# One block for both halves of the program: the engines pass from attention to the router over a semaphore, and the router's tables are made during attention

## What was changed

The two blocks become one. Each engine runs its attention part as a function, increments one semaphore, waits until that semaphore shows all five engines, and goes on with its router part. SyncE no longer waits there for the stores of x; GpSimd waits for them ahead of the first gather instead. The engines wait for their own last results at the end of attention. The router's tables (iotas, constants, the triangular matrix `before`) move to SBUF that lives for the whole program, and GpSimd makes them after its weight splits, during attention; VectorE's memsets in front of the router go with them. The buffer `xt` moves to the start of the arena, and attention's semaphores live to the end of the program.

```diff
-            block = ctx.enter_context(nc.Block())
-            @block.sync
-            def _(sp):
+            def attention_by_sync(sp):
...
-                    sp.wait_ge(s_xst, 16 * TT)
...
+            def attention_by_gpsimd(pool):
...
+                pool.iota(iota_e[:], pattern=[[1, NE]], base=0, channel_multiplier=0, allow_small_or_imprecise_dtypes=True).then_inc(s_tables, 1)
...
+                pool.memset(ones[:], 1.0).then_inc(s_tables, 1)
...
+                pool.tensor_scalar(before[:], rel[:, P:2 * P], 0.0, None, ALU.is_lt).then_inc(s_tables, 1)
...
+                pool.wait_ge(s_tables, 15)
+                pool.wait_ge(s_pool, 2 * len(pieces))
...
+                    act.wait_ge(s_otc, TT)
...
-                            dve.tensor_reduce(L[:, g - 2, :], lgp[:, g % 2].rearrange("p h e -> p e h"), AX.X, ALU.add)
+                            dve.tensor_reduce(L[:, g - 2, :], lgp[:, g % 2].rearrange("p h e -> p e h"), AX.X, ALU.add).then_inc(s_lr, 1)
...
+                    dve.wait_ge(s_lr, TT)
+                    dve.wait_ge(s_xn, TT)
...
             @block.sync
             def _(sp):
+                attention_by_sync(sp)
+                sp.sem_inc(s_half, 1)
+                sp.wait_ge(s_half, 5)
...
             @block.gpsimd
             def _(pool):
-                pool.iota(iota_e[:], pattern=[[1, NE]], base=0, channel_multiplier=0, allow_small_or_imprecise_dtypes=True).then_inc(t_iot, 1)
...
+                attention_by_gpsimd(pool)
+                pool.sem_inc(s_half, 1)
+                pool.wait_ge(s_half, 5)
...
                 def gather(r):
+                    if isinstance(r, int) and r == 0:
+                        pool.wait_ge(s_xst, 16 * TT)
...
             @block.vector
             def _(dve):
+                attention_by_vector(dve)
+                dve.sem_inc(s_half, 1)
+                dve.wait_ge(s_half, 5)
...
-                dve.wait_ge(t_iot, 8)
-                dve.memset(ones[:], 1.0)
-                dve.memset(ones_t[:], 1.0)
...
-                dve.tensor_scalar(before[:], diff, 0.0, None, ALU.is_gt).then_inc(t_tab, 1)
+                dve.sem_inc(t_tab, 1)
...
             @block.tensor
             def _(pe):
+                attention_by_tensor(pe)
+                pe.sem_inc(s_half, 1)
+                pe.wait_ge(s_half, 5)
```

More of the change, by code:

```diff
@@ L68, in attention_moe_mlp @@
         L = sbuf("logits", [P, TT, NE], F32)
+        DIGIT, DIGITS = 5, 6
+        JN = 2 ** DIGIT
+        stepsJ = sbuf("digit_steps", [P, P], I32)
+        first_thr = sbuf("coarse_thresholds", [P, JN], I32)
+        iota_far = sbuf("iota_far", [P, NE], F32)
+        iota_e = sbuf("iota_e", [P, NE], F32)
+        iota_c = sbuf("iota_c", [P, P], F16)
+        who = sbuf("who", [P, TT, 2], BF16)
+        ones = sbuf("ones", [P, P], BF16)
+        before = sbuf("before", [P, P], BF16)
+        ones_t = sbuf("ones_t", [P, TT], F32)
+        edges = sbuf("edges", [P, CT + 1], F32)
+        s_xst = sem("x_rows_stored")
         with ExitStack() as ctx:
-            AR = sbuf("arena", [P, 18600], F32, ctx)
+            AR = sbuf("arena", [P, 17900], F32, ctx)
             used = [0]
@@ L95, in attention_moe_mlp @@
             WIN = 2 * P
-            kT = part(DC * NT * P, True).rearrange("p (c s) -> p c s", c=DC)
+            xt = part(DM, True)
+            kT = part(DC * NT * P).rearrange("p (c s) -> p c s", c=DC)
             V = part(3 * DM).rearrange("p (s m) -> p s m", s=3)
@@ L105, in attention_moe_mlp @@
             PTs = part(4 * 4 * P).rearrange("p (s a k) -> p s a k", s=4, a=2)
-            xt = part(DM)
             OTs = part(DM)
@@ L135, in attention_moe_mlp @@
             psS, psT, psO, psM = ps[0:4], ps[4:6], ps[6], ps[7]
[L139 to L172, removed]
-            block = ctx.enter_context(nc.Block())
+            s_hold = [sem(f"waits_carried_{n}") for n in ("vector", "tensor")]
+            s_par = sem("parameters_loaded")
+            s_wg = sem("gate_weights_loaded")
+            s_iot = sem("iotas_made")
@@ new lines, in attention_moe_mlp @@
+            s_own = sem("vector_own_order")
+            s_ident = sem("identity_ready")
+            s_flag = sem("path_flag_ready")
+            s_const = sem("attention_tables_ready")
+            s_stage = [sem(f"weight_piece_loaded{i}") for i in range(2)]
+            s_pool = sem("pool_own_order")
+            s_ldq = sem("q_loaded")
+            s_ldk = sem("k_loaded")
+            s_ldv = [sem(f"v_loaded{i}") for i in range(3)]
+            s_gv = sem("v_globals_placed")
+            s_zero = sem("pads_zeroed")
@@ new lines, in attention_moe_mlp @@
+            s_qt = sem("q_transposed")
+            s_qe = sem("qT_ready")
+            s_kt = sem("k_transposed")
+            s_ke = sem("kT_ready")
+            s_s = sem("scores_in_psum")
+            s_ttr = sem("scores_biased")
+            s_exp = sem("probs_ready")
+            s_t = sem("probs_transposed")
+            s_ptv = sem("probsT_copied_by_vector")
+            s_pta = sem("probsT_copied_by_scalar")
+            s_gk = sem("k_globals_placed")
+            s_pv = sem("pairs_times_v")
@@ L176, in with_g @@
+            s_otc = sem("heads_out_copied")
+            s_ot = sem("heads_out_transposed")
+            s_xn = sem("x_rows_ready")
+            s_l = sem("head_logits_in_psum")
+            s_lm = sem("head_logits_scaled")
+            s_bown = sem("vector_own_order_by_block")
             def with_g(g):
@@ L184, in attention_moe_mlp @@
             GL = 16
-            s_g = {n: sem(f"general_{n}", ctx) for n in
+            s_tables = sem("router_tables_made")
+            s_lr = sem("logits_summed")
+            s_half = sem("engines_behind_attention")
+            s_g = {n: sem(f"general_{n}") for n in
                    ("load", "vload", "tr", "cp", "s", "biased", "exp", "t", "ptc", "pv", "x", "stored",
@@ L252, in _ @@
                         sp.dma_start(gxr, x_rows[bass.ds(t, 1)].rearrange("a p m -> p (a m)")).then_inc(s_g["rows"], 16)
-            @block.gpsimd
-            def _(pool):
+                    sp.sem_inc(s_xst, 16 * TT)
+            def attention_by_gpsimd(pool):
                 pool.iota(rel[:], pattern=[[-1, 2 * P]], base=P, channel_multiplier=1, allow_small_or_imprecise_dtypes=True).then_inc(s_iot, 1)
@@ L284, in _, with attention_by_scalar @@
                         split(n)
-            @block.scalar
-            def _(act):
+                pool.iota(iota_e[:], pattern=[[1, NE]], base=0, channel_multiplier=0, allow_small_or_imprecise_dtypes=True).then_inc(s_tables, 1)
+                pool.iota(iota_c[:], pattern=[[1, P]], base=0, channel_multiplier=0, allow_small_or_imprecise_dtypes=True).then_inc(s_tables, 1)
+                pool.iota(who[:, :, 0], pattern=[[0, TT]], base=0, channel_multiplier=1, allow_small_or_imprecise_dtypes=True).then_inc(s_tables, 1)
+                pool.iota(who[:, :, 1], pattern=[[1, TT]], base=0, channel_multiplier=0, allow_small_or_imprecise_dtypes=True).then_inc(s_tables, 1)
+                pool.iota(stepsJ[:], pattern=[[1, P]], base=0, channel_multiplier=0).then_inc(s_tables, 1)
+                pool.iota(edges[:], pattern=[[P, CT + 1]], base=0, channel_multiplier=0, allow_small_or_imprecise_dtypes=True).then_inc(s_tables, 1)
+                pool.iota(iota_far[:], pattern=[[1, NE]], base=100, channel_multiplier=0, allow_small_or_imprecise_dtypes=True).then_inc(s_tables, 1)
+                pool.memset(ones[:], 1.0).then_inc(s_tables, 1)
+                pool.memset(ones_t[:], 1.0).then_inc(s_tables, 1)
+                pool.wait_ge(s_iot, 1)
+                pool.tensor_scalar(before[:], rel[:, P:2 * P], 0.0, None, ALU.is_lt).then_inc(s_tables, 1)
+                pool.memset(first_thr[:, 1:2], -0x40000001).then_inc(s_tables, 1)
+                pool.memset(first_thr[:, 2:3], 0).then_inc(s_tables, 1)
+                pool.memset(first_thr[:, 3:4], 0x40000000).then_inc(s_tables, 1)
+                pool.memset(first_thr[:, 0:1], 0x7f7fffff).then_inc(s_tables, 1)
+                pool.memset(first_thr[:, 4:JN], 0x7f7fffff).then_inc(s_tables, 1)
+                pool.wait_ge(s_tables, 15)
+                pool.wait_ge(s_pool, 2 * len(pieces))
+            def attention_by_scalar(act):
                 act.wait_ge(s_iot, 1)
@@ L341, in _, with attention_by_vector @@
                                                accum_out=gst[:, 1:2]).then_inc(s_g["exp"], 1)
-            @block.vector
-            def _(dve):
+                    act.wait_ge(s_g["exp"], NT * H * B)
+            def attention_by_vector(dve):
                 own = [0]
@@ L535, in _, with attention_by_tensor @@
                         dve.tensor_copy(L[:, bass.ds(t, 1), :].rearrange("p a e -> p (a e)"), ps[1][:, 0:NE]).then_inc(s_g["lgc"], 1)
-            @block.tensor
-            def _(pe):
+                    dve.wait_ge(s_g["lgc"], TT + 1)
+            def attention_by_tensor(pe):
                 pe.wait_ge(s_flag, 1)
```

(20 more changed lines are left out.)

## The program it belongs to

```python
# q, k, v: (4, 8, 768, 64); n_global 8, n_local 96; 3072 tokens of width 512; 8 experts, capacity 384
scores = scale * q @ k.T + bias            # masked: global keys, or 0 <= rel < n_local
x = softmax(scores) @ v                    # rows of x: 3072 x 512
logits = x @ w_gate                        # 3072 x 8
order = np.argsort(-logits.flatten())      # greedy: best remaining (token, expert) first
for idx in order:                          # a token goes to one expert, an expert takes 384 tokens
    tok, e = divmod(idx, E)
    if assigned[tok] < 0 and counts[e] < cap:
        assigned[tok] = e; counts[e] += 1
for e in range(E):
    out[assigned == e] = relu(x[assigned == e] @ w1[e]) @ w2[e]
h = out @ w_in
result = (relu(h) + alpha * minimum(h, 0)) @ w_out
```

## Where the time went without the edit

| what | us |
|---|---|
| time, median of 3 runs (lowest to highest) | 1129.58 (1129.44 to 1132.35) |
| the profiled execution's own time | 1130.59 |
| its span in the profile | 1128.8 |
| TensorE matmuls, busy | 1081.6 (96% of the span) |
| VectorE, busy | 649.8 (58%) |
| ScalarE, busy | 464.5 (41%) |
| GpSimd, busy | 463.3 (41%) |

### Profiler output for the unedited kernel

The page is one execution under the profiler, slowest core; times in us unless marked ns, Lnnn a source line. Parts: engine busy times, 40 slices in busy tenths (PEclk is TensorE's granted clock), DMA queues, the critical chain, the costliest instruction groups (busy, mean ns, idle before and its releaser), DMA issues. The chain is left out here.

```text
span 1128.8 us, 23203 instructions
## 1 busy us (share of the span) xinstructions
PE 1081.6 (96%) x8082; PEld 969.9 (86%) x8082; DVE 649.8 (58%) x1831; ACT 464.5 (41%) x1137; POOL 463.3 (41%) x422
## 2 busy tenths in 40 slices
PE   5999999679999999999999999999999999999997
PEld 4888788569988998898889888988998899889986
DVE  6887877574454546454565456545555564545463
ACT  4777777013324332433343343334332433243333
POOL 2766400036225622562354246324631563246224
PEclk9999999659999999999999999999999999999999
DMA  5888654123011401230222023111301130113012
GB/s 125 211 221 213 180 143 108 23 76 94 10 39 47 121 0 37 60 107 0 64 85 55 19 55 102 28 37 46 103 17 37 46 111 9 37 46 121 0 37 74
DMA packets 135618, 83.26 MB, mean 74 GB/s; under 512 B 83920, under 2 KB 118736, under 8 KB 135568
## 3 DMA queue, kind: packets, MB, share of 16 engines
q1 hardware_dynamic: 128928, 60.86, 20.3%
q0 software_dynamic: 6640, 21.76, 6.2%
HBM read 70.02 MB, written 12.58 MB: 73 GB/s over the span
## 5 line engine op out<-in xcount | busy, mean ns | idle before, releaser
L920 POOL TENSOR_TENSOR hT_lo<-g,hT_hi 128x384 fp32r<-128x384 f32 x128 | 138.8, 1084 | 382.9 <-ACT hT_hi L984 382.7
L1252 DVE SCALAR_TENSOR_TENSOR g<-neg,minus_slope,g 128x384 f32<-128x384 f32 x128 | 87.1, 680 | 186.5 <-ACT neg L981 185.5
L1318 PE MATMUL b_bank<-yT_hi,wi_hi 128*128 128x384 f32 x512 | 176.5, 345 | 0.0
L1320 PE MATMUL b_bank<-yT_hi,wi_lo 128*128 128x384 f32 x512 | 172.3, 336 | 0.0
L1319 PE MATMUL b_bank<-yT_lo,wi_hi 128*128 128x384 f32 x512 | 171.8, 336 | 0.0
L1318 PE MATMUL b_bank<-wo_hi,hT_hi 128*128 128x512 f32 x384 | 154.4, 402 | 0.7
L1320 PE MATMUL b_bank<-wo_hi,hT_lo 128*128 128x512 f32 x384 | 151.7, 395 | 0.0
L1319 PE MATMUL b_bank<-wo_lo,hT_hi 128*128 128x512 f32 x384 | 151.3, 394 | 0.0
L984 ACT ACTIVATE hT_hi<-g 128x384 fp32r<-128x384 f32 x128 | 67.2, 525 | 179.0 <-DVE g L1252 179.0
L980 ACT ACTIVATE g<-b_bank 128x384 f32<-128x384 f32 x128 | 62.5, 488 | 166.9 <-PE b_bank L1320 153.8
L1084 DVE TENSOR_TENSOR onehot<-best,digit_thresholds 128x1536 bf16<-128x1536 f32 (+2 forms) x76 | 127.2, 1689 | 1.3
(11 more groups left out here) (188 smaller groups left out, 2113.8 us busy)
## 6 DMA issues: line engine op xcount, KB each, us to landing
w_stage<-in_moe_w_dram SPq DMA_DIRECT2D x134, 256.0 KB, 3.2
arena<-in_q_dram SPq DMA_DIRECT2D x24, 256.0 KB, 3.7
arena<-in_k_dram SPq DMA_DIRECT2D x24, 256.0 KB, 4.5
arena<-in_v_dram SPq DMA_DIRECT2D x24, 256.0 KB, 3.7
x_rows<-arena SPq DMA_DIRECT2D x24, 256.0 KB, 2.8
stage<-in_moe_w_in_dram POOLq DMA_DIRECT2D x16, 256.0 KB, 4.3
stage<-in_moe_w_out_dram POOLq DMA_DIRECT2D x16, 256.0 KB, 4.1
arena<-in_v_dram SPq DMA_DIRECT2D x16, 32.0 KB, 2.7
```

The source lines that it names most:

```text
L920: pool.tensor_tensor(hT[1][:, s % 3, :], g32[:, s % 2, :], hT[0][:, s % 3, :].bitcast(F32), ALU.subtract).then_inc(t_gr, 1)
L1252: dve.scalar_tensor_tensor(g32[:, s % 2, :], neg[:], minus_slope[:, g:g + 1], g32[:, s % 2, :], ALU.mult, ALU.add).then_inc(t_ga, 1)
L1318: pe.matmul(dst, stat[0], mov[0], start=first, stop=False)
L1320: return pe.matmul(dst, stat[1], mov[0], start=False, stop=last_)
```

## A guess before measuring

The path was taken to run over VectorE at the hand-over, and TensorE to bound the loop. The 5.86 us gap less 1.5 saves 4.4 us, plus 0.4 for the clock, 4.8 in all: 1124.8 us, range 1121.5 to 1127.0.

## Measured

About level: a run takes 0.27% more time than it did.

| | before | changed |
|---|---|---|
| time, median of 22 runs each (lowest to highest), us | 1130.94 (1128.36 to 1133.78) | 1133.70 (1131.75 to 1137.01) |
| ratio, 95% interval | | 1.0027 (1.0019 to 1.0035) |
| the profiled execution's own time / span, us | 1130.59 / 1128.8 | 1133.80 / 1132.0 |

The change makes the kernel slower by 0.27%, about 3 us; 4.8 us less was forecast.

The account below looks back on a forecast made before the run.

Parts of the forecast that it names:

- pure cost: End of attention: the change removes the block boundary, with the store's wait and the tables, from a 5.86 us gap.
- What stays ... central 1.5: Hand-over to the router: VectorE's wait for its own result, the jump and the meeting remain, 1.0 to 2.0 us.
- nothing left to do by about 205.4: End of attention: all five engines meeting on the semaphore are finished by about 205.4 us.
- 4.4: Hand-over from attention to router: saving in us, the 5.86 us gap less the 1.5 us that stays.
- An earlier start passes through to the end: After the router: TensorE bounds the loop, so the 4.4 us saved at the hand-over reach the program's end.
- the rival that the forecast named: Loop's first matmuls: TensorE at 0.50 for some 8 us loses about 4 us, 1129.2 us; no separate chance given.
- The term of 0.4 us: Router digits: a shorter gap may hold full clock, worth perhaps 2 us; a fall is likely, so 0.4 added.
- The tables on GpSimd cost nothing: During attention: making the router's tables on GpSimd adds no time, since it idles 79.58 us there.

## Looking back

### Why the prediction was wrong

The forecast was a gain of 4.8 us; the kernel lost about 3 us (ratio 1.0027, 1.0019 to 1.0035). Between the two traces the gap of 8.0 us is 2.6 us at the program's end, 2.4 us at the hand-over and 2.75 us in the loop over the experts; the rest is 0.2 us.

**The main cause is GpSimd's drain at the end of the program, which the forecast did not have.** It counted the boundary between the two blocks as pure cost, to be removed. But the boundary also held a drain of GpSimd that was hidden: 3.55 us near 129 us, where GpSimd had nothing else to do. Without it the last drain took 8.74 us instead of 6.10 us, and the program ended 7.09 us after GpSimd's last issue instead of 4.47 us: 2.6 us, which is most of the loss. With one drain put back into the idle time during attention, the changed kernel took 1131.38 us, 0.9999 of the kernel before (0.9989 to 1.0010). With a drain in every trip of the loop it took 1129.19 us, a ratio of 0.9985 (0.9977 to 0.9994). One test spoke against this and is told below, under what stays open.

**"What stays ... central 1.5": the hand-over was mis-sized.** The forecast put the last store's landing first (near 208.1 us) and the jump and the boundary behind it, in the 1.5 us up to GpSimd's first iota, and so gave jump and meeting 1.0 to 2.0 us. They took 3.88 us. Nor had all engines "nothing left to do by about 205.4": TensorE's jump over the unused general path had run beside the store: 4.08 us before and 3.69 us after, ending within 0.03 us of the landing both times (209.15 us before, not 208.1; 208.88 us after). So taking away the wait for the store gained nothing that can be seen; 1.98 us were gained and not 4.4, and 1.59 us of them are the tables. With the general path left out the branch took 0.18 us and the hand-over 0.66 us. During the jump the queues that carry instructions moved 0.02 and 0.01 MB, and nothing in that stretch with the general path left out. The Trainium skill says the same in "Runtime: NRT & Kernel Launch", section "Instruction fetch mechanics": a taken branch whose target is not in the engine's small window of instructions forces a fetch before execution goes on. The durations and these packets agree with it; which engine's instructions they were the rows don't say. What the jump takes without a store beside it no run shows.

**"An earlier start passes through to the end": it did not.** The loop's first matmul came 2.20 us sooner (254.41 for 256.61), but the first store of output only 0.46 us sooner and the last one 0.55 us later. 1.74 us went in the first trip, whose first 3.6 us had a granted clock of 0.53. This is the rival that the forecast named (half the clock for 8 us of the loop), at less than half its size. The term of 0.4 us that was added for a better clock came near for the router, which took 0.31 us less, and was outweighed in the loop. The half clock at the loop's start is not a fixed cost: of seven traces of the changed kernel and its variants four began the loop with it, of four traces of the kernel before and its variants one did. From the loop's first matmul to its first store these five took 114.1 to 114.6 us, the other six 112.4 to 112.7 us. Whether the change makes it more frequent these runs don't settle; more filler matmuls ahead of the loop gave a full clock in their trace, and a time that can't be told from the changed kernel's (ratio 1.0019, 1.0009 to 1.0030). The other 1.01 us went in the seven later trips, and that is no accident of two traces: they took 755.3 to 756.6 us in the seven traces with the change and 754.3 to 755.1 us in the four without it, if the 1.6 us are taken off by which a store was held up in one trace of each. Even with a drain in every trip of the loop in both kernels, the changed one was no faster (0.9985 and 0.9976 of the kernel before), although its router started sooner.

**"The tables on GpSimd cost nothing"** was right: they ran from 129.7 to 131.6 us, and the first router operation no longer waited for iotas and memsets.

**What stays open.** Three things. Removing the first drain from the kernel before lengthened the time from GpSimd's last issue to the end to 7.09 us too, yet the kernel's time stayed at 0.9999 (0.9988 to 1.0009). The one trace of it was 1.79 us longer than that of the kernel before, with 0.84 us of the missing 2.6 us ahead of the last issue; the runs' ratio shows none of it. And kernels with the same end lie up to 0.2% apart (0.9999 and 0.9979 for two with one drain hidden in attention, behind 32 transfers and behind 96). So the price of the drain is taken from the traces and from the changed kernel's variants, and holds to about 2 us in any one pair. Why the later trips of the changed kernel are slower was not tested. The matmuls from `wo_hi` against `hT_hi` took 406 ns in the mean in all seven traces with the change and 401 or 402 ns in the four without it, some 1.6 us over all 384 of them; the change also moves the addresses of the loop's buffers in SBUF, which is a possible cause and no more.

### What to carry to other kernels

Before removing a block boundary, look at what every engine does in it, the sequencer's rows too: a long drain on an idle engine can be work that turns up somewhere else (2.6 us at the end of the program here), and at the end nobody hides it. A semaphore meeting is cheap (0.66 us here with nothing to jump over), but a jump over a long unused path is not: put a price on it from a branch row of the same trace, and see what ends together with it. Waits that run side by side don't add up: here the store's landing, the jump and the boundary had been taken for a sum. When a change claims time at a hand-over, follow it stage by stage to the end of the program; here 2.2 us gained at the loop's start were gone by its last store.

### What the runs showed of the hardware that was not expected

- GpSimd's drain takes time for each software transfer issued since the last one: 2.69 us for 32 and 7.92 us for 96, both with every transfer landed, 0.084 and 0.082 us each. (The kernel before had 3.55 us for 32, but 0.84 us of it passed before GpSimd's last subtraction had ended.) From the end of the last issue the last drain took 4.24 us for 51 and 6.86 us for 83, 0.083 us each.
- That does not go on: with 147 transfers and no drain between, the last drain took 6.12 us, as for 51; in the kernel before with the same transfers it took 6.10 us. In the first trace the second of the last three stores was issued 3.01 us after the first instead of 1.4 us (3.00 us in the other):
```profile
1120.44 1.02 POOL L928 DMA_INDIRECT out_dram<-x_gathered,idx_now  x1 [1.31 <-issue]
1123.45 1.00 POOL L928 DMA_INDIRECT out_dram<-x_gathered,idx_now  x1 [1.98 <-issue]
```
- The jump over the unused general path took TensorE 3.5 to 4.3 us in ten traces, each time beside a store that landed within 0.03 us of its end; the same instruction took 0.09 us when it was not taken. The store took 3.6 to 4.4 us to land there, and 2.1 us where the path was left out. The Trainium skill gives about 0.108 us for a compare-and-branch in "Advanced Engine Details and Errata", section "Control Flow Timing"; the short ones here (0.09 and 0.18 us) are near it, and the far jump is some 35 times as long.
